# Weight quarters issued at earlier tiles, and logits scaled behind a step's scores

### Which function is being tuned?

```python
# attention: B=2, H=8, S=768, D=64; n_global=8, n_local=96
scores = scale * q @ k.T + bias          # masked outside the local window and the global columns
a = softmax(scores)
x = (a @ v) laid out as [1536, 512]
# experts: E=8, 512 -> 1024 -> 512
logits = x @ w_gate
e_idx = argmax(logits)
gate_w = softmax(logits)[e_idx]
eom = sigmoid(x @ w_output_gate)
for e in range(8):
    ye = relu(x[e_idx == e] @ w1[e]) @ w2[e]
    out[e_idx == e] = gate_w * eom[:, e] * ye
# product network: 512 -> 1536 -> 512
final = ((out @ w_a) * (out @ w_b)) @ w_out
```

### Which lines change?

The quarters of piece 1 are issued at tiles 0 to 3 instead of 2 to 5, the first three of piece 2 at tiles 5, 6 and 7 instead of 6, 7 and 8; the fourth of piece 2 and all of piece 3 keep their tiles. The 16 parts of the split are taken 4, 4, 4, 4 in rounds 1 to 4, where it was 3, 3, 4, 4, 2 in rounds 1 to 5. And in DVE's step `choose(0, ...)`, which scales a tile's logits (and, one step later, ranks the zeros), stands behind the step's two scores instead of ahead of them.

```diff
-        PARTS_BEFORE = (0, 0, 3, 6, 10, 14, 16)
+        PARTS_BEFORE = (0, 0, 4, 8, 12, 16, 16)
...
-            PACED = {2: ((1, 0),), 3: ((1, 1),), 4: ((1, 2),), 5: ((1, 3),), 6: ((2, 0),), 7: ((2, 1),),
-                     8: ((2, 2), (2, 3)), 9: ((3, 0), (3, 1)), 10: ((3, 2), (3, 3))}
+            PACED = {0: ((1, 0),), 1: ((1, 1),), 2: ((1, 2),), 3: ((1, 3),), 5: ((2, 0),), 6: ((2, 1),), 7: ((2, 2),),
+                     8: ((2, 3),), 9: ((3, 0), (3, 1)), 10: ((3, 2), (3, 3))}
...
             def steps(b, it, js, start, first, tail):
                 for j in js:
                     u = BODY * it + j
-                    choose(0, it, j, first, tail)
                     if first and j == PAIRS:
                         dve.wait_ge(s_bias, H)
                     for e in range(2):
...
                             if first and j < PAIRS:
                                 bias_of_others(h)
+                    choose(0, it, j, first, tail)
                     t = tile_at(j, LAG_RANK, first, tail)
```

### Where does the old version spend its time?

The page is one execution under the profiler, slowest core; times in us unless marked ns, Lnnn a source line. Parts: engine busy times, 40 slices in busy tenths (PEclk is TensorE's granted clock), DMA queues, the critical chain, the costliest instruction groups (busy, mean ns, idle before and its releaser), DMA issues.

```text
span 647.7 us, 10741 instructions
## 1 busy us (share of the span) xinstructions
PE 619.1 (96%) x3342; PEld 504.0 (78%) x3343; DVE 275.0 (42%) x662; ACT 264.9 (41%) x501; POOL 94.4 (15%) x190
## 2 busy tenths in 40 slices
PE   8999989978999999999899999999999999999996
PEld 7766666766788888888788888888888878888884
DVE  6688768775554554556425411130211112211110
ACT  2778667635555655657435311122211113111112
POOL 3043324531000001002203200005000002000002
PEclk9999979979999999999999999999999999999998
DMA  8778958765757657656932100004000001000001
GB/s 232 212 196 240 260 171 265 234 203 197 274 166 247 223 175 241 218 189 215 356 126 97 50 1 0 1 1 130 0 0 0 0 0 65 0 0 0 0 0 65
DMA packets 37100, 81.77 MB, mean 126 GB/s; under 512 B 3024, under 2 KB 14416, under 8 KB 36688
## 3 DMA queue, kind: packets, MB, share of 16 engines
q0 software_dynamic: 13072, 53.51, 24.1%
q1 hardware_dynamic: 24000, 27.91, 15.2%
HBM read 65.37 MB, written 16.04 MB: 126 GB/s over the span
## 4 chain that ended last, share of the span: by engine, by line
PE 82%; DVE 7%; DMA 5%; issue 3%; ACT 2%; POOL 1%; ACTq 0%; POOLq 0%; SPq 0%; DVEq 0%
PE wide L605 14%; PE wide L607 13%; PE wide L606 13%; PE bank L605 9%; PE bank L607 9%; PE bank L606 9%; PE bank L661 3%; DVE score L1084 2%; PE bank L687 2%; DMA slot_x<-x_sorted 2%; PE wide L589 2%; PE wide L704 2%; PE wide L639 2%; DMA raw<-wab_in 1%; PE wide L718 1%
## 5 line engine op out<-in xcount | busy, mean ns | idle before, releaser
L607 PE MATMUL wide<-ffn_xT,wbuf 128*128 128x512 f32 x288 | 112.0, 389 | 0.0
L605 PE MATMUL wide<-ffn_xT,wbuf 128*128 128x512 f32 x288 | 112.0, 389 | 0.0
L606 PE MATMUL wide<-ffn_xT,wbuf 128*128 128x512 f32 x288 | 112.0, 389 | 0.0
L1266 DVE TENSOR_TENSOR prod<-wide,a_sb 128x512 f32<-128x512 f32 x36 | 24.9, 691 | 195.4 <-ACT a_sb L944 195.4
L944 ACT ACTIVATE a_sb<-wide 128x512 f32<-128x512 f32 x36 | 21.5, 597 | 187.4 <-PE wide L607 187.4
L1166 DVE TENSOR_TENSOR wbuf<-raw,wbuf 128x2048 f32 (+1 forms) x36 | 80.9, 2288 | 33.9 <-ACT wbuf L868 33.2
L868 ACT ACTIVATE wbuf<-raw 128x2048 f32 (+1 forms) x36 | 66.9, 1907 | 16.5 <-issue 7.6
L606 PEld LDWEIGHTS wide<-ffn_xT,wbuf 128*128 128x128 f32 x288 | 54.1, 188 | 11.2
L607 PEld LDWEIGHTS wide<-ffn_xT,wbuf 128*128 128x128 f32 x288 | 54.1, 188 | 11.2
L605 PEld LDWEIGHTS wide<-ffn_xT,wbuf 128*128 128x128 f32 x288 | 54.0, 188 | 11.2
L845 ACT ACTIVATE prob<-score,negmax 128x256 f32<-128x256 f32 x96 | 47.8, 501 | 22.5 <-DVE negmax L1084 22.2
(11 more groups left out here) (178 smaller groups left out, 999.7 us busy)
## 6 DMA issues: line engine op xcount, KB each, us to landing
raw<-w_in POOLq DMA_DIRECT2D x12, 2048.0 KB, 9.6
raw<-w_in POOLq DMA_DIRECT2D x16, 512.0 KB, 5.7
raw<-wab_in POOLq DMA_DIRECT2D x3, 2048.0 KB, 10.7
k_sb<-k_in SPq DMA_DIRECT2D x12, 448.0 KB, 6.3
slot_x<-x_sorted SPq DMA_DIRECT2D x17, 257.0 KB, 2.8
y_sorted<-slot_y SPq DMA_DIRECT2D x16, 257.0 KB, 6.3
y_sorted<-zeros SPq DMA_DIRECT2D x12, 257.0 KB, 5.3
q_sb<-q_in SPq DMA_DIRECT2D x12, 256.0 KB, 4.9
```

Source lines behind the costliest of these rows:

```text
L605: nc.tensor.matmul(out, left[0], right[0], start=first, stop=False)
L606: nc.tensor.matmul(out, left[0], right[1], start=False, stop=False)
L607: return nc.tensor.matmul(out, left[1], right[0], start=False, stop=last)
L1266: V.tensor_tensor(prod[:, f % 2, :], ab_ps[f % 2][1], a_sb[:], ALU.mult).then_inc(s_g, 1)
```

### How fast was the old version?

| what | us |
|---|---|
| time, median of 3 runs | 646.21 (645.7 to 654.02) |
| time of the profiled execution | 649.33 |
| span of the profiled execution | 647.7 |
| PE busy | 619.1 (96%) |
| DVE busy | 275.0 (42%) |
| ACT busy | 264.9 (41%) |
| POOL busy | 94.4 (15%) |
| chain that ended last, share of PE | 82% |
| mean granted clock of PE | 0.987 |

### What happened to the run time?

The kernel needs nearly the same time, 0.47% less.

| what | before | after |
|---|---|---|
| time, median of 16 runs each | 647.73 (645.22 to 654.02) | 645.37 (644.5 to 647.73) |
| ratio to before | | 0.9953, 95% interval 0.9933 to 0.9974 |
| time of the profiled execution | 649.33 | 644.73 |
| span of the profiled execution | 647.7 | 643.1 |
| mean granted clock of PE in it | 0.987 | 0.996 |

By the ratio the changed kernel is 0.47% faster, 3.0 us with an interval from 1.7 to 4.3 us; the medians of the table are 2.4 us apart, the means 3.2 us. A third of the forecast is missing: it was 4.6 us. One later execution of the kernel before, of 655.27 us, is over 1.5% above its fastest and is left out of all comparisons as slow.

The account below looks back on a forecast made before the run. The prediction took the attention to be bound by a ring through TensorE, VectorE and ScalarE with no engine full, and what follows by TensorE. It summed 646.2 - 5.6 + 1 = 641.6 us, range 637 to 648.

Parts of the forecast that it names:

- That wait, pause and low clock go: Attention: with raw 1's quarters issued at tiles 0 to 3, ScalarE's wait, TensorE's pause and the low clock vanish, -5.6 us.
- That the moved scaling brings nothing, and may cost 1 us: Attention, VectorE: its 0.29 us lay inside a wait, so no gain; a third of it on twelve tiles, +1 us.
- That the conversion parts cancel: Attention rounds: same sixteen parts, one more in each of two rounds and two fewer in the last, about no effect.
- That what the attention saves carries to the end: After the attention: what follows is bound by TensorE, so an earlier start carries to the end.
- The sum for the attention: Attention: -5.6 us for wait, pause and low clock, +1 us for the moved scaling, conversions cancelling.
- the waits' term: Attention: wait, pause and low clock around the last quarter of raw 1 go, -5.6 us.
- The strongest way to a slower end: First tiles' queries and values delayed, scaling costs 3.5 us over all tiles, pause and low clock turn up elsewhere: 650 us.

Follow-up runs that it names:

- another kernel that kept the old tiles: The kernel before with only the scaling of logits moved behind the two scores; 651.43 us, ratio 1.0025 (0.9992 to 1.0058).
- a second comparison: The changed kernel again, no edit, beside 22 runs of the kernel before on another chip; 645.79 us, ratio 0.9959 (0.9934 to 0.9984).
- An experiment that was to keep the wait and take the low clock away: The kernel before with 18 unused matmuls added, meant for TensorE's pause ahead of the logits' transposes; 648.79 us, ratio 1.0005 (0.9984 to 1.0025).

### Why was the prediction right in its parts and off in its size?

The main cause of the measured gain is the load. Before the change ScalarE waited 3.08 us for the last quarter of the second weight matrix in the first trace and 3.24 us in another kernel that kept the old tiles. TensorE then stood 2.74 us, and the low clock followed for about 8 us. In six traces of kernels in which that wait didn't come up, the clock was full throughout the attention. Issuing only those four quarters two tiles sooner, and nothing else, gave a ratio of 0.9955 (0.9924 to 0.9985); the full change gave 0.9953 (0.9933 to 0.9974).

**That wait, pause and low clock go: right.** The forecast of 5.6 us for them came out at 5.8 us in the attention, with the four quarters alone moved. (The forecast took two tiles at 9.12 us each. Odd and even tiles differ, and two together take 9.12 + 8.93 = 18.05 us, which gives 23.87 - 18.05 = 5.8 us.) About 3.4 us of it is low clock and 2.4 us the wait itself.

**That the moved scaling brings nothing, and may cost 1 us: right that it brings nothing, but the cost was put too low.** VectorE stood for the scores with or without it, so the scores came no sooner. Behind the scores the scaling delays the next ones, but only at the odd tiles, where the same step has a part of the weight split: two steps took 4.38 instead of 4.04 us there. In the last full round, where the changed kernel has no part left, they took 3.86 us with the scaling in either place. Put behind the scores by itself, it made the attention 1.9 us longer; in the changed kernel it takes back 1.7 of 6.3 us. With it moved at the even tiles only, nothing was lost. The forecast had spread a third of its 0.29 us over all twelve tiles.

**That the conversion parts cancel: nearly.** Together with the third weight piece's quarters, which come a tile sooner, they save 0.4 us.

**That what the attention saves carries to the end: this step failed.** The sum for the attention was right, 4.6 us forecast and 4.6 and 4.5 us in two traces, and partly by luck: the waits' term was 0.2 us too small, the conversions' 0.4 us at nothing, and the scaling's 0.7 us too small. The whole time fell by 3.0 us (1.7 to 4.3). The forecast reasoned that what follows is bound by TensorE, so that an earlier start carries through. For the work this holds within the error: without its low clock the attention is 1.1 us shorter, and the changed kernel's executions are 0.9 us shorter at the full clock (standard error about 0.5 us). The term that was sized wrong is the low clock. The 3.4 us that it took in the attention of the one profiled execution were counted as a fixed saving; over all timed executions of a second comparison the changed kernel's low clock takes 1.4 us less (4.7 against 6.1 us, standard error 0.6 us). The sum also took these 3.4 us, read in an execution of 649.33 us, off a median of three runs of 646.2 us; over 16 runs the median was 647.73 us.

Two causes of the loss show. First, not every execution of the kernel before has the low clock in the attention: three of 57 have 2.6 us of low clock in all, and no shorter work than the others. So there, by this estimate, the wait came and there was no 3.4 us of low clock to save. How many more are like them isn't known. Second, what follows isn't bound by TensorE everywhere. At the fourth slot of the experts TensorE waits for the load of its tokens. That load took 7.53 us in the trace of before, 8.41 and 9.64 us in the two of the changed kernel, and 9.25 us with the loads and parts changed and the scaling left in place; TensorE waited 0.90, 1.79, 3.04 and 2.62 us. In the last two a low clock followed (0.83 and 0.74, and 0.70 and 0.88, from 160 to 168 us), and TensorE came to this slot 36.2 and 37.3 us behind the last scaling of logits. It was 35.2 us before, and 35.1 us in the first trace of the changed kernel. So the same program loses about 1 us there in one execution and nothing in another. These traces don't tell why the load is slower, nor how much the two causes take on average. Low clock in a third stretch (0.57 from 308 to 312 us) stands in one trace only. An experiment that was to keep the wait and take the low clock away put its matmuls a tile too early, so whether the pause brings the low clock stays untested.

The strongest way to a slower end, queries and values delayed by the earlier loads, didn't show: the scores behind the first scaling start at 28.90 us against 28.79 before.

### What carries over to other kernels?

A load that is needed at one point of a paced pipeline costs nothing until it lands just too late. Find the one wait and look at when it was issued; here four issues, two tiles sooner, were the gain. Work that lies in front of an operation inside a wait is free; moved behind it, it is paid wherever the engine has no slack before its next turn, so check the fullest step and not the average one.

Count low clock in a single trace as what it took in that execution, not as a saving that is sure. Compare span x clock and span x (1 - clock) over many executions before a microsecond of it is entered in a sum. And follow an earlier start to the next load that the engine waits for: a stage in which TensorE is busy nearly all the time can still have one place at which a saving is lost.

### What did the runs show of the hardware?

The same program on the same chip had mean clocks from 0.983 to 0.996 in 35 executions, and times from 645.5 to 653.9 us. The fastest of them had 0.996 and the slowest 0.983. The profile's windows of 4 us show 0.50 and 1.00 and values between them.

The Trainium skill (TensorE: Matmul & The Clock Gate, Part 1) says that the clock gate that follows TensorE's activity has only two levels, 1.2 and 2.4 GHz, and that how many matmuls run at the low one at the start of a kernel differs from run to run. The windows agree with the first, if values such as 0.57 are means over a window in which the level changed. The second no trace here shows for the start; the runs show something wider, low clock in the middle of a kernel in one execution and not in another.

Where it falls wasn't expected. From 160 to 168 us the changed kernel had 1.00 in one trace, and 0.83 and 0.74 in another. At 308 us the kernel with the loads and parts changed and the scaling left in place ran at 0.57 in a stretch in which the changed kernel, with the same work there, had 1.00. The last 4 us of the span, with no work for TensorE, have a mean clock from 0.50 to 0.85 in all eight traces; this lowers the mean clock of an execution and costs nothing.
